# The last token group joins the seven block products in halves of 256 columns, and the outward product runs in three passes behind them

### What does this kernel compute?

```python
# 1. linear attention over 2 x 8 heads x 768 x 64 (not touched by the change) gives x: 1536 x 512
# 2. the gated layer, d_model 512, d_ff 1536:
def _moe_ref(x, w_gate, w_val, w_out):
    g = x @ w_gate
    silu = g * (1.0 / (1.0 + np.exp(-g)))
    val = x @ w_val
    return silu * val @ w_out
# 3. a router over 8 experts, top 1, each expert a 512 -> 1024 -> 512 layer with relu (not touched)
def _moe2_ref(x, w_gate, w1, w2):
    logits = x @ w_gate
    expert_idx = np.argmax(logits, axis=1)
    ...
    for e in range(E):
        h = np.maximum(x[expert_idx == e] @ w1[e], 0.0)
        out[expert_idx == e] = gate_w[expert_idx == e, None] * (h @ w2[e])
    return out
```

### Which lines change?

Group 2 joins the five pairs: its 512 tokens are cut into two halves of 256, which play the part of the two token groups in a second set of seven block products with the same split weights, 12 matmuls of 256 columns for each product, in banks 2 and 3. Features 0 and 1 are computed plainly for all three groups ahead of the loop. No outward product runs in the loop: the hidden rows of all groups are stored to memory, and three passes of twelve units follow, one for each group. The first pass loads and splits the outward weights and keeps them on the chip for the two others; units of hidden rows arrive through a ring of six buffers and are split up to four units ahead. All three passes accumulate in banks 0 to 3, so each starts as the banks of the one before are copied out. GpSimd forms the sums of token blocks for the halves. The routing of a finished group and the first expert's weight splits lie between the units of the passes, and the table and the early gather of the first expert after units 6 and 8 of the last pass.

```diff
+HT = GT // 2
+UNITS = ((0, 0), (1, 0), (2, 0), (0, 1), (1, 1), (2, 1))
+PLAIN = len(UNITS)
+RING = 6
+DEEP = 4
+HELD = NG * NF1
+HIGH_AT = (0, 3, 7, 10, 1, 4, 6, 9, 2, 5, 8, 11)
+LOW_AT = (0, 3, 8, 9, 1, 4, 2, 5, 6, 7, 10, 11)
+LOW_IN_X = 6
...
+FIRST_CHUNKS = {(1, 9): (0, 1), (1, 10): (2, 3), (1, 11): (4, 5), (2, 10): (6,), (2, 11): (7,)}
...
+        def x_of(u):
+
+            return X_TURNS[u % 2]
...
+            def load_h(i):
+                g, f = divmod(i, NF1)
+                n = load_of_h(i)
+                ring_free(n)
+                sp.wait_ge((own_stored, held_stored, late_stored)[g][f % 2], (f // 2 + 1) * 16)
+                sp.dma_start(ring(n), held[i]).then_inc(ring_landed[n % RING], 16)
+
+            def load_w(f):
+                n = load_of_w(f)
+                ring_free(n)
+                sp.dma_start(ring(n), mlp_w[f][:, GV:MW]).then_inc(ring_landed[n % RING], 16)
...
+            for t in range(4):
+                turn_late(t)
+            pool.wait_ge(mixl_ready, mixed(LAST_PAIR, MIXES - 1))
...
+            def bank_free(g, d):
+
+                if g:
+                    pe.wait_ge((x2f_ready, x2f_odd)[d % 2], (g - 1) * 2 + d // 2 + 1)
+                elif d == 0:
+                    pe.wait_ge(pair_hid, result(LAST_PAIR - 1, R21))
+                elif d == Y_B:
+                    pe.wait_ge(c11_b_ready, LAST_PAIR)
+                elif d == X_B:
+                    pe.wait_ge(hid_b_ready, result(LAST_PAIR, R21))
+
+            def held_out(g, f):
+                i = g * NF1 + f
+                if g == 0:
+                    pe.wait_ge(held_wol, f + 1)
+                pe.wait_ge(held_hl, i + 1)
                 for d in range(KD):
+                    if f == 0:
+                        bank_free(g, d)
                     for n, (w, x) in enumerate(split_terms):
-                        last = mm(bank[:, d, :], (woh, wol)[w][wo][:, d * P:(d + 1) * P],
-                                  (hh, hl)[x][h][:, :], start=(f == 0 and n == 0), stop=True,
+                        last = mm(bank[:, d, :], (w_high, w_low)[w](f)[:, d * P:(d + 1) * P],
+                                  h_split(i, x), start=(f == 0 and n == 0), stop=True,
                                   skip_group_check=True)
                     if f == NF1 - 1:
...
+                def given_late(kh, h):
+                    return [x[:, kh * KH:(kh + 1) * KH, 2 * GT + h * HT:2 * GT + (h + 1) * HT] for x in (xh, xl)]
...
+                    if i in turn:
+                        pe.wait_ge(turnl_b_ready, turn[i] + 1)
+                    if i == A11:
+                        if u > 1:
+                            pe.wait_ge(hid_b_ready, result(u - 1, R21))
+                    elif i == S1:
+                        if u > 1:
+                            pe.wait_ge(c11_b_ready, u - 1)
+                    elif i in (S2, S4, S3):
+                        pe.wait_ge(kept_b_ready, late_kept(u, i - S2))
+                    elif i == A12:
+                        pe.wait_ge(c12_b_ready, u)
+                    else:
+                        pe.wait_ge(c22_b_ready, u)
+                    for n in range(2):
+                        where = bank[:, Y_B if i in (S1, S4, A12) else X_B, n * HT:(n + 1) * HT]
+                        at = 0
+                        for w, x in split_terms:
+                            for k in range(KH):
+                                last = mm(where, mix(i, w)[:, n * KH * P + k * P:n * KH * P + (k + 1) * P],
+                                          moving_late[i][x][:, k, :], start=(first and n == 0 and at == 0),
+                                          stop=(at == 3 * KH - 1), skip_group_check=True)
+                                at += 1
+                    last.then_inc(prod_b_ready, 1)
...
-            pe.wait_ge(xl_ready, 2 * GTT - 1)
-            gate_val(0, 0)
-            pe.wait_ge(xl_ready, NT)
             pe.wait_ge(state_ready, 2 * LAST_STATE)
-            gate_val(1, 0)
-            gate_val(0, 1)
-            gate_val(1, 1)
-            out_product(0, 0)
+            for v in range(PLAIN):
+                gate_val(v)
             for u in range(1, LAST_PAIR + 1):
                 products(u)
-                if u == 1:
-                    out_product(0, 1)
-                else:
-                    pair_out(u - 1, 0)
-                    pair_out(u - 1, 1)
+            for f in range(NF1):
+                held_out(0, f)
             pe.wait_ge(router_landed, 16)
             pe.wait_ge(router_padded, 1)
             pe.wait_ge(pool_setup, 10)
-            pair_out(LAST_PAIR, 0)
-            pair_out(LAST_PAIR, 1)
-            gate_val(NG - 1, 0)
             pe.wait_ge(c11_ready, both(LAST_PAIR, 1))
-            logit_product(0)
-            for j in range(NF1):
-                held_out(j)
-                if j == 0:
-                    turn_logits(0)
-                if j == 3:
-                    ranks(0)
-            first_half(NG - 1, NG - 2)
-            second_half(NG - 1, end=True)
+            pe.wait_ge(pair_hid, result(LAST_PAIR, R21))
+            for g in range(1, NG):
+                for f in range(NF1):
+                    held_out(g, f)
+                    if f == 0:
+                        logit_product(g - 1)
+                    if f == 1:
+                        turn_logits(g - 1)
+                    if f == 3:
+                        ranks(g - 1)
+                    if g == NG - 1 and f == 6:
+                        table_a()
+                    if g == NG - 1 and f == 8:
+                        transpose_a()
...
+            def combine_late(u, r):
+
+                if r == R12:
+                    dve.wait_ge(prod_b_ready, late_product(u, S4))
+                    dve.wait_ge(kept_b_ready, late_kept(u, 2))
+                    V.tensor_tensor(c12_b[:, :], bank[:, Y_B, :], c12_b[:, :], ALU.add).then_inc(c12_b_ready, 1)
+                elif r == R22:
+                    dve.wait_ge(prod_b_ready, late_product(u, S3))
+                    dve.wait_ge(kept_b_ready, late_kept(u, 1))
+                    V.tensor_tensor(c22_b[:, :], bank[:, X_B, :], c22_b[:, :], ALU.add).then_inc(c22_b_ready, 1)
+                else:
+                    dve.wait_ge(prod_b_ready, late_product(u, A12))
+                    dve.wait_ge(kept_b_ready, late_kept(u, 0))
+                    V.tensor_tensor(c11_b[:, :], bank[:, Y_B, :], c11_b[:, :], ALU.add).then_inc(c11_b_ready, 1)
+
+            def finish_late(u, r):
+
+                part = (c12_b, c22_b, c11_b)[r] if r != R21 else bank[:, X_B, :]
+                if r == R21:
+                    dve.wait_ge(prod_b_ready, late_product(u, A22))
+                else:
+                    dve.wait_ge((c12_b_ready, c22_b_ready, c11_b_ready)[r], u)
+                dve.wait_ge(sig_b_ready, result(u, r))
+                V.tensor_tensor(sgs_b[r][:, :], part[:, 0:HT], sgs_b[r][:, :], ALU.mult).then_inc(sg_b_ready, 1)
+                dve.wait_ge(sg_b_ready, result(u, r))
+                dve.wait_ge(late_stored[H_OF_B[r][0]], u * 16)
+                V.tensor_tensor(h_late(r), part[:, HT:2 * HT], sgs_b[r][:, :], ALU.mult).then_inc(hid_b_ready, 1)
...
+            def held_unit(i):
+                g, f = divmod(i, NF1)
+                if g == 0:
+                    if LOW_AT[f] >= NF1 - 2:
+                        dve.wait_ge(late_stored[LOW_AT[f] - NF1 + 2], NF1 // 2 * 16)
+                    low(w_low(f), ring(load_of_w(f)), w_high(f), held_woh, f + 1, held_wol)
+                low(h_split(i, 1), ring(load_of_h(i)), h_split(i, 0), held_hh, i + 1, held_hl)
...
+                split_mix(u, S4)
+                split_mix(u, S3)
                 if u < LAST_PAIR:
                     sum_weights(u + 1)
-                split_rows(u, 0)
                 split_mix(u, A12)
                 split_mix(u, A22)
                 more(A11)
-                split_rows(u, 1)
+                ahead(0)
                 more(S1)
+                ahead(1)
                 combine(u, R12, 0)
                 more(S2)
+                combine(u, R12, 1)
                 gated(u, R12)
-                combine(u, R12, 1)
                 hidden(u, R12)
-                combine(u, R22, 0)
-                more(S4)
-                combine(u, R22, 1)
+                combine_late(u, R12)
+                finish_late(u, R12)
+                ahead(2)
+                for n in range(2):
+                    combine(u, R22, n)
                 gated(u, R22)
                 hidden(u, R22)
-                combine(u, R11, 0)
-                more(S3)
-                if u == LAST_PAIR:
-                    split_gate_val(NG - 1, 0)
-                combine(u, R11, 1)
+                combine_late(u, R22)
+                finish_late(u, R22)
+                for n in range(2):
+                    combine(u, R11, n)
                 gated(u, R11)
                 hidden(u, R11)
+                combine_late(u, R11)
```

(294 more changed lines are left out.)

377 lines of the change are left out of this document (142 added, 235 removed).

### What did one profiled run look like?

How to read it: one execution, slowest core, us unless ns; L and a number is a source line. 1 busy time by engine, 2 the same in 40 slices (tenths; PEclk the granted TensorE clock), 3 DMA queues, 4 the chain that set the end, 5 groups by cost and what they waited for, 6 DMA issues and landing times.

```text
span 520.6 us, 8534 instructions
## 1 busy us (share of the span) xinstructions
PE 512.5 (98%) x3199; PEld 437.8 (84%) x3199; DVE 367.4 (71%) x622; ACT 249.9 (48%) x433; POOL 70.7 (14%) x86
## 2 busy tenths in 40 slices
PE   8999999999999999999999999999999999999995
PEld 8998888888888887887888888778999999999994
DVE  7889998795865647954766675466788687786820
ACT  4754464635353424432424454366565555555511
POOL 5752000000000000010000120044131120301001
PEclk9999999999999999999999999999999999999999
DMA  8996134213130303747344656258999999986011
GB/s 286 381 333 218 51 113 162 102 61 123 40 121 22 102 20 128 226 146 230 102 147 127 232 169 234 92 179 254 318 332 319 294 260 290 275 289 190 1 28 37
DMA packets 37095, 91.58 MB, mean 176 GB/s; under 512 B 7494, under 2 KB 17734, under 8 KB 33470
## 3 DMA queue, kind: packets, MB, share of 16 engines
q1 hardware_dynamic: 28062, 77.61, 44.8%
q0 software_dynamic: 3712, 11.30, 7.3%
q10 hardware_dynamic: 5280, 2.13, 1.7%
HBM read 78.58 MB, written 13.34 MB: 177 GB/s over the span
## 4 chain that ended last, share of the span: by engine, by line
PE 98%; issue 1%; POOL 0%; POOLq 0%; ACT 0%
PE bank L1021 18%; PE bank L946 17%; PE bank L1236 15%; PE bank L1246 13%; PE bank L954 13%; PE bank L978 6%; PE bank L866 2%; PE bank L1150 2%; PE bank L904 2%; PE bank L1169 2%; PE bank L877 2%; PE bank L912 1%; PE bank L1277 1%; PE bank L893 1%; PE bank L1033 1%
## 5 line engine op out<-in xcount | busy, mean ns | idle before, releaser
L1709 DVE TENSOR_TENSOR ewl<-stages,ewh 128x1024 fp32r<-128x1024 f32 x50 | 60.7, 1223 | 12.7 <-ACT ewh L1322 12.7
L1246 PE MATMUL bank<-ewh,eh 128*128 128x512 f32 x192 | 59.5, 391 | 0.0
L1322 ACT ACTIVATE ewh<-stages 128x1024 fp32r<-128x1024 f32 x50 | 52.1, 1051 | 0.1
L1654 ACT ACTIVATE eh<-bank 128x240 fp32r<-128x240 f32 x48 | 17.9, 372 | 52.7 <-PE bank L1236 52.5
L708 POOL DMA_DIRECT2D stages<-expert_w x8 | 4.6, 577 | 256.7 <-DVE more_hl L1709 182.8
L1246 PE MATMUL bank<-ewl,eh 128*128 128x512 f32 x96 | 37.9, 394 | 0.0
L1236 PEld LDWEIGHTS bank<-exh,ewh 128*128 128x128 f32 x224 | 33.1, 188 | 4.2
L1246 PEld LDWEIGHTS bank<-ewh,eh 128*128 128x128 f32 x192 | 32.9, 189 | 4.3
L1236 PE MATMUL bank<-exl,ewh 128*128 128x240 f32 x224 | 34.6, 277 | 0.0
L946 PE MATMUL bank<-xh,gvh 128*128 128x512 f32 x128 | 34.4, 391 | 0.0
L946 PE MATMUL bank<-xl,gvh 128*128 128x512 f32 x128 | 34.2, 389 | 0.0
(11 more groups left out here) (296 smaller groups left out, 1191.8 us busy)
## 6 DMA issues: line engine op xcount, KB each, us to landing
stages<-expert_w SPq DMA_DIRECT2D x21, 1024.0 KB, 8.0
stages<-mlp_w SPq DMA_DIRECT2D x23, 768.0 KB, 4.5
stages<-attn_in SPq DMA_DIRECT2D x18, 512.0 KB, 6.5
stage<-expert_w SPq DMA_DIRECT2D x7, 1024.0 KB, 9.3
stages<-expert_w POOLq DMA_DIRECT2D x8, 512.0 KB, 5.6
stages<-mlp_w SPq DMA_DIRECT2D x13, 256.0 KB, 3.6
stage<-attn_in SPq DMA_DIRECT2D x6, 512.0 KB, 6.9
held<-c SPq DMA_DIRECT2D x12, 256.0 KB, 2.0
```

Of the source, the lines that this page charges most:

```text
L1246: last = mm(bank[:, Y_BANK + t, 0:DM], (ehh, ehl)[z][f % 2][:, t * P:(t + 1) * P], expert_bufs(par)[w][:, f, KD * P:], start=(f == 0 and n ...
L1322: return nc.scalar.activation(dst, src, ACT.Copy)
L1654: nc.scalar.activation(slots(ehh[f % 2]), hidden_psum(f), ACT.Relu).then_inc(ehh_ready, 1)
L1709: V.tensor_tensor(dst, src, high.bitcast(F32), ALU.subtract).then_inc(inc, 1)
```

### How long did it take before?

| | before |
|---|---|
| median of 3 runs | 522.83 us (522.8 to 524.42) |
| profiled execution, its own time | 522.95 us |
| span of its trace | 520.6 us |
| TensorE (PE) busy | 512.5 us, 98% |
| VectorE (DVE) busy | 367.4 us, 71% |
| ScalarE (ACT) busy | 249.9 us, 48% |
| chain that ended last | PE 98%, issue 1% |
| granted TensorE clock | 0.998 |

### What happened to the run time?

Change in run time: +2.6%.

| | before | after |
|---|---|---|
| median | 522.82 us (522.27 to 524.42, 4 runs) | 536.92 us (535.87 to 537.42, 4 runs) |
| ratio after to before, 95% interval | | 1.0262 (1.0235 to 1.0289) |
| span of the profiled execution | 520.6 us | 533.9 us |
| PE busy | 512.5 us, 98% | 514.1 us, 96% |
| share of PE in the chain that ended last | 98% | 86% |

The account below looks back on a forecast made before the run. PE was taken to bound the kernel: 54.4 us of matmuls go and 49.9 us come, 4.5 us off its path, with 0.5 us allowed for small waits; predicted 518.6 us, range 516.6 to 522.2.

Parts of the forecast that it names:

- Taking only TensorE's matmuls and the loop as the path: Where the change acts, time follows PE's matmul queue, 0.227 us per 512 columns, as long as other engines stay off its path.
- The early gather as the way to the slower side: Last pass: gather must fit two units of 2.7 us; stalling PE 6 us or more gives about 525 us; slower 0.11.
- The saving of matmuls: PE's queue: 240 matmuls of 512 columns go, 54.4 us; 420 of 256 come, 49.9 us; 4.5 us off, at most 6.8.
- VectorE inside the loop: Per loop pass VectorE needs 22.5 us against PE's 29 us; tight near the end, 4.2 against 4.15 us, but slack absorbs it.
- The hand-over behind the loop: Small waits may appear where a pass changes banks; 0.5 us allowed.

### Why was the prediction wrong?

The forecast was 518.6 us, range 516.6 to 522.2; the kernel took 536.92 us. The main cause of the slowdown is that the first expert's weight splits, which ScalarE and VectorE do between the units of work, came closer together than their loads can follow. (A unit of the outward passes is the twelve matmuls of one block of hidden features; a split makes the high and the low part of a piece of weights, whose loads of 512 KB go by turns into the two halves of one buffer.) Spreading them over two passes, with nothing else changed, brought the kernel from 536.92 to 525.91 us, and leaving out the loads of six of the eight while keeping all splits in place brought it to 525.2 us.

- **Taking only TensorE's matmuls and the loop as the path: this step failed.** The prediction said that time follows PE's queue as long as the other engines stay off its path, checked VectorE for the loop, and never priced what stands between the units of the outward passes. Before, the eight splits lay in five units of 24 and 12 matmuls, 36 x 0.227 = 8.2 us each; now six of them lie behind three units of 12 matmuls, 2.7 us each. The four loads that held up a split there took 4.1 to 6.5 us from issue to the split's start, and each was issued only when the split two before it had freed its half of the buffer. ScalarE waited 12.7 us for these loads between 275 and 303 us, where the kernel before shows 0.1 us, and the hidden rows and bank copies that PE needed stood behind it. PE lost 2.2 us ahead of the last unit of the second pass and 6.1 us at the start of the third.
- **The clock was not in the sum.** The prediction priced every matmul at the full clock. After the gap of 6.1 us the granted clock was 0.51, the lower level of 1.2 GHz, from 302.87 to 306.63 us: nine matmuls of 512 columns took 302.87 to 306.86 us, 4.0 us, where 9 x 0.227 = 2.0 us is the rate at the higher level of 2.4 GHz. The Trainium skill, page "TensorE: Matmul & The Clock Gate", section "What's actually happening", says that a gate passes half or all of the clock's pulses by how busy the array has been of late; the trace agrees, with its 0.51 and 1.00. So the splits cost 2.2 + 6.1 + 2.0 = 10.3 us by the trace; spreading them gained 11.0 us on the changed kernel, and 9.7 us where the other cause was already gone.
- **The early gather as the way to the slower side: right as a danger, but its size and what held it were off.** The prediction feared that the gather of the first expert's rows would not be done within two short units, with a chance of about one in ten, at 6 us or more in all. It cost PE a wait of 2.4 us and 1.7 us at the lower clock behind it, 4.1 us. Moving the transpose that needs the rows two units later took 5.0 us off the changed kernel, and 3.7 us where the splits had been spread. What held the gather was not the table or VectorE, as written: the slots (which rows to fetch) were there at about 326.4 us, but ScalarE's stores of the group's rows landed only at 328.36 us, and the gather was issued at 329.49 and landed at 333.86 us.
- **The saving of matmuls: right.** 4.5 us less work for PE was forecast, from 240 matmuls of 512 columns that go and 420 of 256 that come. 240 matmuls of 512 columns went, 54.4 us. The gates and the loop took 46.58 to 225.63 us, 179.05 us; less 564 matmuls of 512 columns at 0.2267 us, the 420 of 256 columns cost 51.2 us, against 49.9 us forecast. The net is 3.2 us instead of 4.5 us, mostly because each block of twelve matmuls of 512 columns behind one of 256 takes 0.03 us longer, 35 times.
- **VectorE inside the loop: right.** The prediction held that it keeps up; PE was busy for all 179.05 us of the gates and the loop.
- **The hand-over behind the loop: mis-sized.** 0.5 us was allowed for small waits where a pass changes banks. PE stood still from 227.7 to 229.10 us, 1.4 us, for VectorE's last late result: six of its operations, 226.05 to 229.04 us, came in a row behind the last product.
- **The rest.** In the changed kernel the first gate product starts 0.8 us later, at 46.58 instead of 45.81 us; ScalarE copies more attention tiles there, but that this is the reason is not shown. The terms close: 10.3 + 4.1 + 1.4 + 0.8 - 3.2 = 13.4 us, and the spans differ by 13.3 us. With both repairs, 3.2 us less work, 1.4 us more for the hand-over and 0.8 us for the start leave 1.0 us of gain; 0.7 us was measured (522.26 us, ratio 0.9986, 0.9973 to 0.9998). The forecast's own terms, 522.8 - 4.5 + 0.5, give 518.8 us and not 518.6; nothing hangs on it.

Not tried: a third half of the buffer for the loads. The 3.9 us in which ScalarE issues the row stores, right ahead of the first of the close splits, is not enough by itself: with the splits spread it stood in ScalarE's queue at the same place, and PE had no wait behind it.

### What carries over to other kernels?

When a change shortens the units of a pipeline, everything that was spaced by counting units comes closer in time: go through each side job between them, and compare its load's time to land plus its buffer's release with the new distance in us, not in units. A side job on an engine whose queue also holds work for the bottleneck may wait for memory only as long as the bottleneck has prepared work: here at most four units of 2.7 us, 10.9 us, while two pairs of loads, one behind the other, took 16.3 us (283.3 to 299.6 us). A trace in which the bottleneck does not wait for such a job says that the old spacing had slack, not how much; read it from the helper engines' waits and from the time each load takes to land.

### What did the runs show of the hardware?

- A wait of 2.2 us (291.7 to 293.9 us) left the granted clock at 1.00 for the matmuls behind it, while waits of 2.4 us (331.6 to 334.0 us) and 6.1 us were followed by 0.51 for more than 3 us. So a wait of PE can cost 1.7 to 2.0 us on top of its own length. What sets the first two apart, no run here shows.
- 512 KB through GpSimd's queue took 6.5 and 6.1 us in the two loads of the chain. The Trainium skill, page "DMA: Bandwidth & Descriptors", section "Anatomy of one DMA — SWDGE (gpsimd) path", fits 2.0 us plus the bytes at 436 GB/s; an estimate from that page is 3.2 us. The measurement decides: these two took twice as long, and the median of all eight such loads was 4.9 us. They ran beside loads of hidden rows; that this made them longer was not tested.
- A matmul of 256 columns with fresh weights cost 0.119 us and one of 512 columns 0.227 us: 0.119 is 0.006 us more than half of 0.227, so cutting a block in two halves costs about 5% of its time.
